# Order of work at block changes, in the prologue and in phase B of an attention, bilinear and PReLU kernel

## The edit

T1 and T2 of phase A (x_t1, x_t2) go from GpSimd to VectorE, and the operands' splits are put at other places in the programs of ScalarE and VectorE. On TensorE the transposes of the probabilities come one product later (two, with the product of the next step), the attention products also. In the prologue the first weights w_ab have two raw buffers. In phase B the loads of y, of the output weights (seven buffers in place of four) and of the first g tiles are issued by ScalarE; some buffers change places.

```diff
+    def raw_set(f):
+        return f % 2 if f < 4 else 1
-        wo_raw = [at(f"wo_raw{i}", op_at[i] + 4, [2, TOK]) for i in range(4)]
-        wo2_at = [8 * i if i < 5 else 144 + 8 * (i - 5) for i in range(STEPS)]
+        wo_raw = [at(f"wo_raw{i}", op_at[i] + 4, [2, TOK]) for i in range(OPS)]
+        wo2_at = [8 * i if i < 5 else 114 + 8 * (i - 5) for i in range(STEPS)]
-        g_hl_at = [114 + 8 * i if i < 3 else 168 + 8 * (i - 3) for i in range(O_SLOTS)]
+        g_hl_at = [144 + 8 * i for i in range(O_SLOTS)]
...
 # SP
+            load_wab(1)
...
-                if s in (4, 8, 12):
-                    load_wab(s // 4)
+                if s in (6, 9):
+                    load_wab(s // 3)
...
-                    if pair == 4 and n < LAST:
-                        load_y(n + 1)
-                    if n == LAST and pair == 0:
-                        for i in range(4):
-                            load_wo(i)
-                    if n == LAST and pair == 4:
-                        for m in range(G_SLOTS):
-                            load_g(m)
-                    if n == LAST and pair == 6:
-                        for i in range(4, STEPS):
-                            load_wo(i)
...
 # GpSimd, prologue and phase A
+            wab_sums(0)
+            wab_sums(1)
             for c in range(PROLOGUE_COUPLES):
-                wab_sums(c)
-                pool.wait_ge(wab_summed, 4 * c + 4)
-                build(c + 1)
                 wab_split_lo(c)
-            x_t1(0)
-            x_t2(0)
+                pool.wait_ge(wab_lo, c + 1)
+                build(c + 1)
+                if c < 2:
+                    wab_sums(c + 2)
             x_t3(0)
             x_t4(0)
...
-                if n < LAST and f == (7 if n < LAST - 1 else 3):
-                    x_t2(n + 1)
+                if n < LAST and f == FA - 1:
+                    x_t3(n + 1)
...
-                if n < LAST and f == (5 if n < LAST - 1 else 1):
-                    x_t1(n + 1)
-                if n and f == 0:
-                    x_t4(n)
                 ab2(s)
                 if n < LAST and f == FA - 1:
-                    x_t3(n + 1)
+                    x_t4(n + 1)
...
 # TensorE
-                if attend_in(s) is not None:
-                    transpose_probs(attend_in(s))
                 a_product(s, 3)
                 if follows:
                     a_product(s + 1, 0)
+                if attend_in(s) is not None:
+                    transpose_probs(attend_in(s))
                 a_product(s, 4)
                 a_product(s, 5)
+                if follows:
+                    a_product(s + 1, 1)
                 if attend_in(s) is not None:
                     attend(attend_in(s))
-                if follows:
-                    a_product(s + 1, 1)
                 a_product(s, 6)
...
 # ScalarE, phase A
+                if n and f == 0:
+                    x_hi(n, T4)
...
-                if n < LAST and f == FA - 1:
+                if n < LAST and f == FA - 2:
                     x_hi(n + 1, T2)
                     x_hi(n + 1, T1)
+                if n < LAST and f == FA - 1:
                     x_hi(n + 1, B21)
                     x_hi(n + 1, T3)
                     x_hi(n + 1, B22)
-                if s in (1, 2, 3, 5):
-                    wab_split_hi({1: 4, 2: 5, 3: 6, 5: 7}[s])
+                if s in (1, 2, 3, 4):
+                    wab_split_hi(s + 3)
...
 # ScalarE, phase B
+                    if pair == 4 and 0 < n < LAST:
+                        load_y(n + 1)
                     keep_p1(n, a)
                     keep_p1(n, b)
+                    if n == LAST and pair == 0:
+                        for i in range(OPS):
+                            load_wo(i)
+                    if n == LAST and pair == 2:
+                        for m in range(G_SLOTS):
+                            load_g_first(m)
+                    if n == LAST and pair == 4:
+                        load_wo(OPS)
...
 # VectorE, prologue
+                if s == ATTEND_AT[3] // 4:
+                    x_t2(0)
+                    x_lo(0, T2)
...
                 if s == 12:
                     x_lo(0, B11)
+                    x_t1(0)
+                    x_lo(0, T1)
-            for j in (T1, T2, B21, T3, B22, T4):
+            for j in (B21, B22, T3, T4):
                 x_lo(0, j)
...
 # VectorE, phase A
+                if n and f == 0:
+                    x_lo(n, T4)
+                if n < LAST and f == FA - 1:
+                    x_lo(n + 1, T2)
+                if s in (2, 4):
+                    wab_split_lo(s + 2)
                 if couple is not None:
                     for i in range(2):
                         shift(2 * couple + i)
-                if n and f == 0:
-                    x_lo(n, T3)
-                    x_lo(n, B22)
+                if s in (3, 5):
+                    wab_split_lo(s + 2)
+                if n < LAST and f == FA - 1:
+                    x_lo(n + 1, T1)
                 a_c22(s)
-                if n < LAST and f == FA - 1:
-                    x_lo(n + 1, T2)
...
                 a_c12(s)
...
+                if n < LAST and f == FA - 1:
+                    x_lo(n + 1, B21)
                 if follows:
                     a_u2(s + 1)
-                if n and f == 0:
-                    x_lo(n, T4)
-                if n < LAST and f == FA - 2:
-                    x_lo(n + 1, B11)
-                if n < LAST and f == FA - 1:
-                    x_lo(n + 1, T1)
                 a_c21(s)
                 ab1(s)
                 if follows:
                     a_v(s + 1)
+                if n < LAST and f == (5 if n < LAST - 1 else 1):
+                    x_t1(n + 1)
+                if n < LAST and f == FA - 2:
+                    x_lo(n + 1, B11)
+                    x_t2(n + 1)
                 if n < LAST and f == FA - 1:
-                    x_lo(n + 1, B21)
-                if s in (2, 3, 4, 5):
-                    wab_split_lo(s + 2)
+                    x_lo(n + 1, T3)
+                    x_lo(n + 1, B22)
```

More of the change, by code:

```diff
@@ L217, in attention_bilinear_prelu @@
         w3o_stored = [sem(f"w3o_stored{i}") for i in range(2)]
-        wab_loaded = sem("wab_loaded")
+        wab_loaded = [sem(f"wab_loaded{i}") for i in range(2)]
         wab_summed = sem("wab_summed")
@@ L257, in attention_bilinear_prelu @@
         gt_stored = [[sem(f"gt{i}_stored{q}") for q in range(4)] for i in range(2)]
-        wo_loaded = [sem(f"wo_loaded{i}") for i in range(4)]
+        wo_loaded = [sem(f"wo_loaded{i}") for i in range(OPS)]
         wo_hi_ready = sem("wo_hi_ready")
@@ L289, in wab_parts @@
         def wab_parts(f):
-            rw = wab_raw[f // 4]
-            return split_parts(wab_op(f), rw[:, 0, :], rw[:, 1, :], wab_sum[f // 4][:, :, :])
+            rw = wab_raw[raw_set(f)]
+            return split_parts(wab_op(f), rw[:, 0, :], rw[:, 1, :], wab_sum[raw_set(f)][:, :, :])
         def x_blocks(b):
@@ L348, in load_wab @@
                     sp.wait_ge(xt4_made, 1)
-                elif f:
-                    sp.wait_ge(wab_lo, f)
-                sp.dma_start(wab_raw[f // 4][:, :, :], w_ab[f].rearrange("p a k c -> p a (k c)")).then_inc(wab_loaded, 16)
+                elif f >= 2:
+                    sp.wait_ge(wab_lo, f - 1 if f < 4 else f)
+                sp.dma_start(wab_raw[raw_set(f)][:, :, :],
+                             w_ab[f].rearrange("p a k c -> p a (k c)")).then_inc(wab_loaded[raw_set(f)], 16)
             def store_wab(f):
@@ L395, in load_ab, with load_y @@
                 sp.dma_start(ab_raw[m % AB_RAW][:, :], ab_dram[g, f]).then_inc(ab_loaded[m % AB_RAW], 16)
[L397 to L412, removed]
+            def load_y():
+                sp.wait_ge(prod_done[6], A_STEPS)
+                for t in range(2):
+                    sp.wait_ge(y_stored[t], 16)
+                    for h in range(2):
+                        q = 2 * h + t
+                        sp.dma_start(yb[q][:, :, :], y_dram[t][:, 2 * h:2 * h + 2, :]).then_inc(yb_loaded[q], 16)
             def load_w(i):
@@ L430, in store_g @@
                 sp.dma_start(dst[:, q, :], gt[i % 2][:, q, 0:width(n)]).then_inc(gt_stored[i % 2][q], 16)
[L432 to L438, removed]
             def load_g(m):
@@ L443, in load_g @@
                 n, t = divmod(g, 2)
[L444 to L447, removed]
+                sp.wait_ge(g_lo_ready, m - G_SLOTS + 1)
                 done = 16 * ((STEPS * n + i) // 2 + 1)
@@ L474, in _ @@
                         load_v(c + 1)
-                if s in (4, 8, 12):
-                    load_wab(s // 4)
-                    if s == 8:
-                        store_wab(1)
+                if s in (6, 9):
+                    load_wab(s // 3)
             load_qk(5)
+            store_wab(1)
             store_wab(3)
@@ L500, in _ @@
                     load_ring(s + 3)
-                if s == FA * LAST + 1:
+                if s == FA * LAST:
```

(125 more changed lines are left out.)

## The program it belongs to

```python
def _attn_ref(q, k, v):                     # (8, 8, 576, 64), chunks of 64
    scores = scale * np.matmul(q_c, k_c.transpose(0, 1, 2, 4, 3))
    scores = scores - np.max(scores, axis=-1, keepdims=True)
    attn = np.exp(scores)
    attn = attn / (np.sum(attn, axis=-1, keepdims=True) + 1e-09)
    out = np.matmul(attn, v_c)
    ...
x = attn_out                                # as (4608, 512)
x = ((x @ w1) * (x @ w2) @ w3) @ w_out      # w3 (1024, 1024), w_out (1024, 512)
h = x @ w_in                                # (4608, 2048)
g = np.maximum(h, 0.0) + alpha * np.minimum(h, 0.0)
return g @ moe2_w_out                       # (4608, 512)
```

## Baseline

| | us |
|---|---|
| median of three runs | 1529.63 |
| profiled execution, own time | 1529.21 |
| its span | 1527.4 |
| TensorE matmuls busy | 1451.1 (95%) |
| VectorE busy | 798.3 (52%) |
| ScalarE busy | 434.3 (28%) |
| GpSimd busy | 368.9 (24%) |

### Its profile

One profiled execution on the slowest core, in us unless ns is written; L12 is line 12 of the kernel. 1 busy time (PEld: TensorE's weight loads), 2 busy tenths in 40 slices (PEclk: granted clock), 3 DMA queues, 4 the chain that ended last, 5 costly groups with the idle time before them and its releaser, 6 DMA issues.

```text
span 1527.4 us, 19235 instructions
## 1 busy us (share of the span) xinstructions
PE 1451.1 (95%) x7440; PEld 1200.6 (79%) x7440; DVE 798.3 (52%) x1102; ACT 434.3 (28%) x711; POOL 368.9 (24%) x306
## 2 busy tenths in 40 slices
PE   7979889989989989999999999999989999999998
PEld 5757667868868788888887888888978888888887
DVE  6665565565464553244323545454487555555550
ACT  4633332332331122343332222221212222222221
POOL 5672452352442210013454110101330000000000
PEclk9989899999999999999999999999989999999999
DMA  7634463544543465555434353433654333333430
GB/s 263 237 122 138 152 219 134 178 160 173 179 145 138 165 220 154 178 173 173 138 122 168 111 166 110 166 110 138 205 175 158 104 117 124 125 124 124 128 107 28
DMA packets 96412, 230.92 MB, mean 151 GB/s; under 512 B 9920, under 2 KB 16064, under 8 KB 92608
## 3 DMA queue, kind: packets, MB, share of 16 engines
q1 hardware_dynamic: 88688, 208.71, 40.4%
q10 hardware_dynamic: 7632, 20.97, 3.5%
HBM read 144.71 MB, written 84.93 MB: 150 GB/s over the span
## 4 chain that ended last, share of the span: by engine, by line
PE 78%; DVE 4%; DMA 3%; issue 1%; ACT 1%; SPq 1%; POOL 0%; ACTq 0%; DVEq 0%
PE bank L757 25%; PE bank L758 25%; PE bank L761 25%; PE bank L792 1%; PE bank L772 1%; DVE xop L1306 1%; DMA ab_dram<-ga_w 1%; DMA g_half<-gt 1%; DMA w3o_raw<-w3o_dram 1%; DMA g_dram<-gt 1%; DVE g_raw L1542 0%; PE bank L782 0%; DVE neg L1539 0%; DVE wab_ring L1306 0%; POOL wop L731 0%
## 5 line engine op out<-in xcount | busy, mean ns | idle before, releaser
L1496 DVE TENSOR_TENSOR gt<-bank,gt 128x512 f32<-128x512 f32 (+1 forms) x200 | 125.5, 636 | 199.8 <-PE bank L761 177.7
L757 PE MATMUL bank<-wo,g_hl 128*128 128x512 f32 x576 | 224.9, 390 | 1.8 <-DVE g_hl L1306 1.8
L758 PE MATMUL bank<-wo,g_hl 128*128 128x512 f32 x576 | 224.8, 390 | 0.0
L761 PE MATMUL bank<-wo,g_hl 128*128 128x512 f32 x576 | 224.6, 390 | 0.0
L757 PE MATMUL bank<-yop,wop 128*128 128x512 f32 x448 | 175.0, 391 | 1.9 <-ACT gt L1233 1.9
L761 PE MATMUL bank<-yop,wop 128*128 128x512 f32 x448 | 175.0, 391 | 0.0
L758 PE MATMUL bank<-yop,wop 128*128 128x512 f32 x448 | 175.0, 391 | 0.0
L1306 DVE TENSOR_TENSOR g_hl<-g_raw,g_hl 128x1024 fp32r<-128x1024 f32 x72 | 90.2, 1253 | 135.6 <-ACT g_hl L1248 135.6
L1248 ACT CAST g_hl<-g_raw 128x1024 fp32r<-128x1024 f32 x72 | 75.5, 1049 | 276.7 <-PE bank L761 245.7
L757 PEld LDWEIGHTS bank<-wo,g_hl 128*128 128x128 f32 x576 | 108.5, 188 | 24.6 <-issue 2.2
L761 PEld LDWEIGHTS bank<-wo,g_hl 128*128 128x128 f32 x576 | 108.5, 188 | 22.8
(11 more groups left out here) (152 smaller groups left out, 2604.9 us busy)
## 6 DMA issues: line engine op xcount, KB each, us to landing
g_dram<-gt SPq DMA_DIRECT2D x128, 256.0 KB, 2.4
g_raw<-g_dram SPq DMA_DIRECT2D x64, 512.0 KB, 4.1
wab_ring<-wab_dram SPq DMA_DIRECT2D x16, 1792.0 KB, 7.8
qk<-qkv SPq DMA_DIRECT2D x36, 512.0 KB, 5.4
ab_raw<-ab_dram SPq DMA_DIRECT2D x72, 256.0 KB, 2.8
vh<-qkv SPq DMA_DIRECT2D x36, 256.0 KB, 3.6
y_dram<-y_out ACTq DMA_DIRECT2D x9, 1024.0 KB, 4.1
yb<-y_dram SPq DMA_DIRECT2D x18, 512.0 KB, 6.8
```

The costliest lines, as they stand in the source:

```text
L757: nc.tensor.matmul(dst, stat(HI), mov(HI), start=first, stop=False, skip_group_check=onto)
L758: nc.tensor.matmul(dst, stat(LO), mov(HI), start=False, stop=False, skip_group_check=onto)
L761: return nc.tensor.matmul(dst, stat(HI), mov(LO), start=False, stop=last, skip_group_check=onto)
L1496: return nc.vector.tensor_tensor(tile(n, i, dst), bank[BANKS_XYZ[i % 2][k]][:, 0:width(n)], tile(n, i, src), ALU.add)
```

## On the chip

Change in run time: -1.4%.

The kernel takes 1506.68 us after the change (median of four runs, 1506.53 to 1507.85) against 1530.24 us before it, measured beside it on the same chip. The ratio is 0.9863, with a 95% interval from 0.9846 to 0.9881. The profiled execution's span is 1505.0 us against 1527.4 us, 22.4 us less.

The account below looks back on a forecast made before the run. TensorE was taken to set the time, busy 1451.1 of 1527.4 us, so only its waits and low-clock stretches could be won back. Terms 8 + 10 + 11 + 4 = 33 us gave 1497 us, range 1479 to 1518 us.

Parts of the forecast that it names:

- Prologue end, 8 us back: Between 80 and 100 us: 8 us back of 9.2 us idle and the time lost to a granted clock of 0.74.
- T1 and T2 should be ready while the last w3 products run: Prologue end: made earlier on VectorE, T1 and T2 should end TensorE's 6.81 us wait for an xop part.
- The way to a slower kernel that the forecast thought strongest: VectorE's subtractions delay bank additions at changes, ScalarE's fourteen loads stall the half block: about 1535 us; slower by over 0.5%: 0.05.
- Early phase A, 10 us back: Between 140 and 200 us: 10 us back of TensorE's losses to waits and low clock.
- the first of the two reasons: Early phase A: transposing one product later gives GpSimd's scaling of soft slack; transposes had waited 6.1 us for it.
- The second: Early phase A: the weight splits come earlier; no size of its own within the 10 us.
- Block changes, 11 us back: Three changes in phase A: xop waits of 19.3 us, about half eaten by new waits; 11 us back, clock included.
- The foreseen new waits: Block changes: waits for bank additions behind VectorE's inserted subtractions, expected to eat about half of the gain.
- Phase B, 4 us back: From 1120 to 1140 us, 4.0 us idle: earlier output-weight loads let GpSimd split sooner, 4 us back.

Follow-up runs that it names:

- the fastest of the variants: Changed kernel with GpSimd's builds ahead of the weights' low splits in the prologue and T1's split of block 0 one step later: 1491.07 us, ratio 0.9758.

## Looking back

### Why the prediction was right in the time and wrong in its parts

The main cause of the measured outcome is the earlier splitting of the weights 4 to 7 into high and low parts, in the first block of phase A. With these splits put back alone the kernel took 1526.3 us, and with these splits alone in the kernel before it took 1508.4 us, against 1506.7 us for the whole change and 1530.2 us before. They share one raw buffer: load, sums on GpSimd, high part on ScalarE, low part on VectorE, and only then the next load. Before, the low part came at the end of a step; ScalarE then stood at the high part for 10 to 11 us, twice, until the load had landed, with the exponentials and the copies of the probabilities behind it. The trace of the kernel before shows it, with the waits of TensorE that came of it:

```profile
start us, us, engine line op out<-in xcount [idle before <-releaser]
...
145.28 0.62 ACT L1047 CAST wab_ring<-wab_raw_late 128x512 fp32r<-128x512 f32 x1 [11.26 <-DMA wab_raw_late<-w_ab]
...
152.43 1.08 PE L782 MATMUL bank<-ident,soft 128*128 128x128 f32 x4 [3.10 <-POOL soft L569]
...
161.58 0.62 ACT L1047 CAST wab_even<-wab_raw_late 128x512 fp32r<-128x512 f32 x1 [10.57 <-DMA wab_raw_late<-w_ab]
...
167.27 3.68 PE L792 MATMUL bank<-probs_t,vh 128*64 128x128 f32 x32 [5.04 <-ACT probs_t L993]
```

With the splits moved, steps 1 to 7 of the block took 87.8 instead of 107.9 us. Everything else in the change adds up to about nothing: it won about 22 us and lost 20 us.

The forecast was 1497 us, 33 us less than before; the trace shows 22.4 us less, inside the range. That the time fell inside it is in part luck: the prologue term, with step 0 of the first block, missed by 21 us to one side and early phase A by 10 us to the other. Term by term:

- **Prologue end, 8 us back.** Wrong. T1 and T2 were indeed ready, and the wait of 6.81 us for T2 went, with step 0 of the block 6.7 us shorter. But the step "T1 and T2 should be ready while the last w3 products run" looked only at TensorE's last wait, not at what stands behind the moved work on the other engines. The prologue grew from 82.7 to 102.7 us. Two orders did that. GpSimd's build of the block-diagonal keys had come to stand behind the low split of the weights: moved ahead again, alone, it brought the start of phase A to 91.3 us and the time to 1495.6 us. And ScalarE's high part of T1 stood ahead of its copies of the last probabilities: moved behind them as well, it brought the start to 83.8 us and the time to 1491.1 us. This term, with its sign, is the largest miss of the sum. The way to a slower kernel that the forecast thought strongest, VectorE at the changes and ScalarE in the half block, was not this one.
- **Early phase A, 10 us back.** The direction was right, the size half of what came, and the first of the two reasons wrong. The later transposes do nothing there: with them put back the kernel took 1506.8 us. The second, the earlier weight splits, was the cause, but the forecast did not say which wait they would end. The waits of transposes and attention were the end of a chain that began at the weight load, which ScalarE's and GpSimd's own idle times in front of the readers of that load show and the table of TensorE's waits does not. Of the 20.1 us, 12.6 us are TensorE's idle time, which is zero now; the other 7.5 us are time at the lower granted clock, whose mean rose from 0.90 to 0.99.
- **Block changes, 11 us back.** Right: the three blocks take 294.9 instead of 305.5 us, 10.6 us less. The foreseen new waits are there: after each change TensorE waits 2.1 us for a bank addition that stands behind inserted subtractions on VectorE, and up to 1.0 us for an operand, where it waited 6.4 us for operands before. Which of the moves at the changes does this was not isolated; the transposes do not, for the three blocks take 295.0 us with them put back. The half block of phase A, whose change the forecast left out, is 2.5 us shorter, although TensorE now waits 7.3 us in it for a bank addition.
- **Phase B, 4 us back.** The size fits, the place only in part. In the traces the last phase is 3.6 us shorter and the full blocks of phase B 1.8 us, while its half block is 1.3 us longer; the phase between A and B, which the forecast left out, is 1.5 us longer. In the half block ScalarE issues fourteen loads for 7.66 us. TensorE waits 1.30 us for the copy behind them, and 4.25 us for the next pair's copy, where it waited 0.49 us before: that copy waits for stores whose order is fixed, and the first of them was issued only after the delayed copy. So the stall that the forecast had named in its strongest way to a slower kernel came, at 5.6 us. Shorter waits for VectorE's additions, 1.9 us in place of 4.7, make up for part of it. These parts are read from the traces, not tested alone.

The subtraction for T2 took 2.34 us on GpSimd and 1.23 us on VectorE. In the changed kernel a subtraction of that size for a low part took 1.17 us on VectorE at 104 us, with GpSimd idle, and 2.41 us at 97 us, where GpSimd ran a subtraction beside it. The Trainium skill, on the page "SBUF — State Buffer", section "Who interferes with whom", says that a VectorE instruction with two inputs in SBUF contends with a GpSimd instruction that reads SBUF; by that rule the longer time is expected, and the trace agrees.

ScalarE stood idle for 6.64 us at T1 and then ran the copies of the probabilities, whose input had been there before T1's. The Trainium skill, on the page "TensorE: Matmul & The Clock Gate", section "Architectural detail: the array is 16× 32×32, not 1× 128×128", says that ScalarE and VectorE are strict FIFO; by that rule the copies could not pass the waiting operation, and the trace agrees.

### What to carry to other kernels

Where several engines take turns at one staging buffer, put the operation that frees it as early as its engine can do it: here the place of the low split set when the next load was issued, and 20 us hung on it. A wait in the table of the bound engine names the last link only; follow it back through the in-order programs of the other engines to the first thing that was late before you price it. And when work gets a new place in an engine's program, ask for every instruction behind that place what it waits for and who waits for it: two such moves in the prologue cost some 19 of the 20 us lost there, and two small reorderings won 15.6 of them back in the measured time.

### What the runs showed of the hardware

After TensorE's wait of 6.08 us at 113 us the matmuls start about 0.43 us apart, against 0.23 us in the products ahead of it, at a granted clock of 0.50 from 113.0 to 116.4 us, the lower of the two levels (1.2 against 2.4 GHz). After the wait of 2.13 us at 211 us the granted clock was also 0.50, from 213 to 215 us; after the wait of 1.01 us at 221 us it stayed at 1.00. So waits of a few us can cost more than their length: in steps 1 to 7 of the first block 12.6 us of idle time took 20.1 us. Fourteen loads issued on ScalarE's queue kept its program for 7.66 us, 0.55 us each, ahead of copies that TensorE waits for; four stores kept it for 4.36 us in the changed kernel and for 2.18 us in the fastest of the variants.
